# The positive part of phi moves from ScalarE to GpSimd

## The diff under test

`positive_q` is gone from ScalarE. GpSimd gets `phi_line`, which computes max(q, 0) as q + max(-q, 0), from `phi_exp` before the exponential overwrites it. So `exp_q` now waits for `phi_line`. For pairs 1 to 15 `phi_line` stands on GpSimd behind `round_vm` of the same pair and `low_vm` of the pair before, and ahead of `factors` of the pair before; for pair 0 it stands before the loop.

```diff
+            def phi_line(p):
+                u = p % 2
+                pool.wait_ge(q_negated, p + 1)
+                if p >= 2:
+                    pool.wait_ge(turned[TAIL], p - 1)
+                q = nat[:, u, QT * P:2 * QT * P].rearrange("p (t c) -> p t c", t=QT)
+                pool.tensor_tensor(phi[:, u], q, phi_exp[:, :, :], ALU.add).then_inc(phi_line_done, 1)
+
...
+            phi_line(0)
             for g in range(1, PAIRS + 2):
...
                 if is_pair(g - 1):
                     round_vm(g - 1)
                 if is_pair(g - 2):
                     low_vm(g - 2)
+                if is_pair(g - 1) and g >= 2:
+                    phi_line(g - 1)
+                if is_pair(g - 2):
                     factors(g - 2)
...
-            def positive_q(p):
-                u = p % 2
-                if p >= 2:
-                    act.wait_ge(turned[TAIL], p - 1)
-                q = nat[:, u, QT * P:2 * QT * P].rearrange("p (t c) -> p t c", t=QT)
-                act.activation(phi[:, u], q, ACT.Relu).then_inc(phi_line_done, 1)
-
             def exp_q(p):
-                act.wait_ge(q_negated, p + 1)
+                act.wait_ge(phi_line_done, p + 1)
                 act.activation(phi_exp[:, :, :], phi_exp[:, :, :], ACT.Exp, scale=-1.0).then_inc(phi_exp_done, 1)
...
             negative_q(0)
-            positive_q(0)
             exp_q(0)
...
-                if is_pair(g - 2) and g > 2:
-                    positive_q(g - 2)
                 if is_pair(g - 3):
                     round_chunk(g - 3, C00)
                 if is_pair(g - 2) and g > 2:
                     exp_q(g - 2)
                     exp_last(g - 2)
```

## What the kernel has to compute

```python
B, H, S, D = 4, 8, 576, 64
scores = where(causal, -1e9, q @ k.T / sqrt(D))
a = exp(scores - scores.max(-1)); a /= a.sum(-1) + 1e-9
local = a @ v
phi = lambda x: where(x > 0, x, exp(x) - 1) + 1      # = max(x, 0) + exp(min(x, 0))
q_p = phi(q)
mem_out = (q_p @ M_prev) / (q_p @ z_prev + 1e-6)
g = 1 / (1 + exp(-beta))
x = g * mem_out + (1 - g) * local                    # 2304 tokens x 512
x = elu(x @ w_in1) @ w_out1                          # 512 -> 2048 -> 512
h = x @ w_in2
out = (h * clip(h + 3, 0, 6) / 6) @ w_out2
```

## The kernel as it stood

| what | value |
|---|---|
| time, median of 3 runs | 1031.43 us (1031.26 to 1031.65) |
| the profiled execution: its time | 1030.87 us |
| its span | 1029.1 us |
| TensorE busy in the span | 1010.4 us (98%) |
| VectorE | 629.6 us (61%) |
| ScalarE | 320.3 us (31%) |
| GpSimd | 169.9 us (17%) |
| from 112 to 140 us: TensorE, VectorE, ScalarE, GpSimd busy | 27.04, 23.23, 25.84, 22.18 of 28 us |
| granted TensorE clock in that stretch | 1.00 |

### One profiled run, no edit

One profiled execution on the slowest core, in us unless ns is written; L12 is line 12 of the kernel. 1 busy time (PEld: TensorE's weight loads), 2 busy tenths in 40 slices (PEclk: granted clock), 3 DMA queues, 4 the chain that ended last, 5 costly groups with the idle time before them and its releaser, 6 DMA issues.

```text
span 1029.1 us, 13986 instructions
## 1 busy us (share of the span) xinstructions
PE 1010.4 (98%) x5216; PEld 820.4 (80%) x5216; DVE 629.6 (61%) x1170; ACT 320.3 (31%) x744; POOL 169.9 (17%) x240
## 2 busy tenths in 40 slices
PE   5999999999999999999999999999999999999998
PEld 3776667778888888888998888888888888888897
DVE  4888888888664444443445566755655655565565
ACT  5999999994322011211212233001000100100000
POOL 5577877770000000000000000000000000000000
PEclk8999999999999999999999999999999999999999
DMA  5443344312330000000000132000000100100010
GB/s 185 125 154 127 133 147 141 117 55 65 111 99 4 1 1 1 0 0 0 1 1 1 62 103 82 21 1 15 27 0 0 41 0 0 41 0 0 0 42 21
DMA packets 22161, 49.49 MB, mean 48 GB/s; under 512 B 5200, under 2 KB 5344, under 8 KB 22112
## 3 DMA queue, kind: packets, MB, share of 16 engines
q1 hardware_dynamic: 21968, 48.84, 14.5%
q10 hardware_dynamic: 144, 0.00, 0.0%
HBM read 44.04 MB, written 4.79 MB: 47 GB/s over the span
## 4 chain that ended last, share of the span: by engine, by line
PE 86%; ACT 7%; DVE 5%; issue 1%; DMA 0%; POOL 0%; DVEq 0%; ACTq 0%
PE ps L595 38%; PE ps L609 19%; PE ps L617 19%; ACT prob L743 3%; PE ps L481 3%; DVE x_all L1048 2%; PE ps L520 2%; PE ps L551 1%; ACT x_low L749 1%; PE ps L526 1%; DVE pt_lo L1015 1%; DVE neg_max L1001 1%; PE ps L484 1%; ACT phi_exp L791 1%; DVE x_all L1055 1%
## 5 line engine op out<-in xcount | busy, mean ns | idle before, releaser
L595 PE MATMUL ps<-x_hi,w 128*128 128x512 f32 (+1 forms) x1280 | 362.8, 368 | 0.0
L595 PEld LDWEIGHTS ps<-x_hi,w 128*128 128x128 f32 x1280 | 232.8, 189 | 40.9
L595 PE MATMUL ps<-x_lo,w 128*128 128x512 f32 (+1 forms) x640 | 235.4, 368 | 0.0
L609 PE MATMUL ps<-h_hi,w 128*128 128x512 f32 (+1 forms) x640 | 181.2, 368 | 0.0
L617 PE MATMUL ps<-w,h_hi 128*128 128x512 f32 x576 | 177.8, 390 | 0.0
L595 PEld LDWEIGHTS ps<-x_lo,w 128*128 128x128 f32 x640 | 120.6, 188 | 20.1
L609 PEld LDWEIGHTS ps<-h_hi,w 128*128 128x128 f32 x640 | 116.0, 189 | 19.9
L1092 DVE CAST h_hi<-act_tmp 128x512 fp32r<-128x512 f32 (+1 forms) x160 | 64.0, 400 | 110.5 <-PE ps L609 58.6
L838 ACT ACTIVATE act_tmp<-ps 128x512 f32<-128x512 f32 (+1 forms) x80 | 44.4, 555 | 275.7 <-PE ps L595 275.6
L617 PEld LDWEIGHTS ps<-w,h_hi 128*128 128x128 f32 x576 | 107.2, 188 | 21.6
L609 PE MATMUL ps<-h_lo,w 128*128 128x512 f32 (+1 forms) x320 | 117.7, 368 | 0.0
(11 more groups left out here) (122 smaller groups left out, 1164.8 us busy)
## 6 DMA issues: line engine op xcount, KB each, us to landing
nat<-nat_in SPq DMA_DIRECT2D x16, 768.0 KB, 4.4
qk<-qk_t SPq DMA_DIRECT2D x15, 608.0 KB, 4.1
stage<-w_in SPq DMA_DIRECT2D x32, 256.0 KB, 2.7
stage<-w_out SPq DMA_DIRECT2D x32, 256.0 KB, 3.0
out<-rows_out SPq DMA_DIRECT2D x18, 256.0 KB, 2.1
r_rows<-r_dram SPq DMA_DIRECT2D x32, 128.0 KB, 2.7
r_rows<-r_dram SPq DMA_DIRECT2D x32, 16.0 KB, 2.7
qk<-qk_t SPq DMA_DIRECT2D x1, 352.0 KB, 5.0
```

Of the source, the lines that this page charges most:

```text
L595: mm = pe.matmul(ps[:, bank:bank + width], w[:, n, wp, 0, cols], xp[:, m, 0:width], start=(m == 0 and part == 0), stop=(m == KM - 1 and pa ...
L609: mm = pe.matmul(ps[:, Y_AT + 512 * m:Y_AT + 512 * m + width], w[:, n, wp, 1, cols], hp[:, n % 2, 0:width], start=(n == 0 and part == 0), ...
```

## On the chip

Run time went up by 4.7%.

| | before | after |
|---|---|---|
| time, median (range) | 1031.46 us (1031.26 to 1031.65) | 1079.82 us (1077.56 to 1081.96) |
| the profiled execution: its time | 1030.87 us | 1077.56 us |
| its span | 1029.1 us | 1075.8 us |
| ratio, with its 95% interval | 1 | 1.0469 (1.044 to 1.0498) |
| TensorE, VectorE busy | 1010.4, 629.6 us | 1028.3, 632.6 us |

The change makes the kernel 48.4 us slower. Its four runs form two pairs, near 1077.7 and near 1081.9 us. The work moved as intended: ScalarE is busy 12.3 us less and GpSimd 23.3 us more. TensorE is busy 18 us more, though it has the same 5216 matmuls.

The account below looks back on a forecast made before the run. In the attention stage ScalarE's order, with the VectorE and TensorE steps it alternates with, was taken to set the pace, 14.18 us a round. About 14 rounds x 1.7 = 24 us more gave 1055 us, range 1045 to 1063.

Parts of the forecast that it names:

- The Relu is off the chain.: ScalarE, attention stage: removing the 0.74 us Relu in 16 pairs gives next to nothing, since VectorE's row maximum comes last.
- The delayed Exp makes each round 1.7 us longer, 14 rounds, 24 us.: ScalarE's Exp of phi waits for GpSimd's add; wide exponential 2.2 us later, about half a microsecond taken back; loss repeats.
- TensorE's next scores wait, and then go on as before.: TensorE's next scores wait for the delayed wide exponential; the TensorE-bound expert layers behind begin later by the same amount.
- GpSimd has the room, and its later products harm nobody.: GpSimd idles 2.83 us per round, enough for the 1.55 us add; its later products shift 1.6 us, as their readers do.
- The other side.: TensorE far enough ahead that the add precedes the Exp: 0.3 us per pair, about 1027 us; faster by over 0.2%: 0.04.

## Review

### Why the prediction was wrong: the side was right, the size half of it

The prediction was 1055 us, between 1045 and 1063; the kernel took 1079.8. The main cause of the 48.4 us is the new wait: ScalarE's Exp of phi waits up to 3.5 us in each round for an add that stands behind 3 us of rounding on GpSimd. The wait acts in two ways: it makes every round longer, and it leaves TensorE idle for long enough that in most rounds its clock falls to half. With that wait alone taken away (the Exp writes into its own buffer, the add stays) the kernel took 1035.2 us, against 1031.3 before. The prediction named the first of the two, and had nothing for the second. Point by point:

**The Relu is off the chain.** Right. With it left out altogether the kernel took 1030.7 us, the same as before (ratio 0.9986 to 1.0006). The 11.8 us of ScalarE only lengthen its wait for VectorE's row maximum: from 0.44 to 0.92 us in rounds in which weights are rounded too and from 0.22 to 0.93 us in the others, in the version with the add moved early.

**The delayed Exp makes each round 1.7 us longer, 14 rounds, 24 us.** The mechanism was right, the term somewhat too small. The prediction added 1.7 to a round of 14.18 us, which gives 15.9, and the changed round at full clock takes 15.93. But 14.18 was the length of only 6 of the 13 rounds measured before, those in which weights are rounded; the other 7 took 13.7 and came to the same 15.93, because a loop through GpSimd (TensorE's first rows, rounding, add, Exp, scores, back to the first rows) has one length for all. So 6 x 1.75 + 7 x 2.2 = 25.9 us over those rounds, against the 24 us predicted. At full clock, with TensorE's gap filled, the whole kernel took 1061.0 us, 28.3 us above the 1032.7 of the version with the add moved ahead of the rounding. A smaller added wait (the Exp waits only until v is split, nothing moved) set all rounds to 14.50 us and cost 7.9 us.

**TensorE's next scores wait, and then go on as before.** This was the step that failed, as something the sum did not have at all. The sum counted TensorE's delay and took its work behind the delay at its old length. In fact the wait left TensorE idle for 2.1 us, and in 10 of 13 rounds the granted clock then fell to 0.50, 1.2 in place of 2.4 GHz, for some 3.5 us, and for longer in one: such rounds took 17.3 to 18.7 us in place of 15.9. With 1.9 us of matmuls of no use put into the gap, the clock stayed at 1.00, every round took 15.9 us, and the kernel went from 1079.8 to 1061.0 us. That is 18.8 us for the clock, and it is what took the time out of the range; without it the time would have been inside. The profiled executions agree: 16.9 us between them, 15.8 of it in the 13 rounds (222.9 us in all against 207.1). The profile of before could not show it, since each of TensorE's waits there is 0.2 to 0.3 us long; it did show, at 0.88, that the clock was low in the first 28 us, where TensorE was busy for 17.5.

The Trainium skill, "TensorE: Matmul & The Clock Gate", section "What's actually happening", has the clock at either full or half rate by how busy TensorE has lately been, and the section "HAM oscillation — how this bites in real kernels" describes a wait that recurs in every iteration and lets the clock fall each time. The trace agrees with the first: 1.00 and 0.50 are the levels. With the second it agrees in part. The fall recurs, but in 10 of 13 rounds and not in all, and the page's example has waits for DMA of about 3 to 5 us, where 2.1 us were enough here. The measurement decides.

**GpSimd has the room, and its later products harm nobody.** Half right. With the add in the time in which GpSimd waits for TensorE, all of it costs 1.4 us (1032.7 us, interval of the ratio 1.0004 to 1.0023). But at the place that the change chose, it costs 3.9 us even without the wait. With the low parts of the weights put behind the product with z, for which VectorE had waited up to 1.3 us, the excess was 2.8 us (the intervals of the two overlap) and the rounds of 14.7 us were back at 14.2; rounds without weights stayed at 14.00 us in place of 13.72, as TensorE's transposes of phi, which start right behind GpSimd's scaling, started 0.28 us later.

**The sum that the runs give:** 1.4 us for the same work at a good place, 28.3 us for the late place at full clock, 18.8 us for the clock. That these come to 48.5 is no check, since they are the steps between four measured times in a row (1031.3, 1032.7, 1061.0 and 1079.8 us). What supports them is that the rounds give 25.9 us for the late place and 15.8 us for the clock on their own. The times come from different sets of runs, and those of the changed kernel alone lie 4.4 us apart. The first two both contain a part of what GpSimd's later products cost, which was not split further.

**The other side.** That the add would be done before ScalarE needs it was the condition for about 1027 us. The condition was brought about by moving the add, and gave 1032.7 us, no gain: ScalarE's shorter list only waits longer for the row maximum, and TensorE is busy 13.5 of the 13.7 us of a round without weights, which leaves little to win there.

### What to carry to other kernels

Moving work off a busy engine gains nothing where that engine waits for another right behind it (1030.7 us with the work left out altogether), and can cost whatever the new hand-over waits for: look for the operation ahead of the moved one on its new engine, and what that waits for, before looking at how much room the engine has. If the new engine has an idle stretch that ends with a wait, put the work ahead of the wait; here that was worth 47 us against the late place, though nothing against the kernel before. And where a wait gets long enough to leave TensorE without work in each round, price the clock too: the work behind the gap may run at half speed, as it did here in 10 of 13 rounds.

### What the runs showed of the hardware

The fall of the clock is not the same for gaps of the same length. A gap of 2.14 us (39.6 to 41.7 us) was followed by a clock of 1.00, and one of 2.15 us in the next round by 0.50; 3 of 13 rounds escaped. The total varies more than that of any other kernel here, from 1077.6 us at a mean clock of 0.976 to 1082.0 us at 0.971. Gaps of 0.7 us (with the Exp waiting only until v is split) and of 0.4 us (with 8 matmuls put into the gap) were followed by no fall between 28 and 260 us: the clock stayed at 1.00. What exactly decides it was not tried.

One matmul with fp32 operands of 128x128 and 128x64 shows up as two instructions, and 16 instructions took 1.90 us. That is why the first try at filling the gap, with 16 matmuls, took 3.68 us in a round, twice what was meant.
